# Last x chunk turned in three PSUM banks, first two feed-forward tiles split by halves across ScalarE and VectorE

## The diff under test

Five things change together.

- The last chunk's x is transposed into three banks (0, 2, 3) with a signal for each; ScalarE copies the first and third part, VectorE the middle one, and the logit matmuls of that chunk wait for one part each. The two constant matmuls ahead of these transposes become one.
- The maximum over the first three chunks' logits of the last sequence is taken apart and earlier; after the last logits only the other three chunks' are reduced.
- The transposes of the exponentials come before the matmul that spreads the maxima, and VectorE copies their result before it reduces that spread.
- The first two hidden tiles are made in halves of 256 tokens. The near halves go to banks 0 and 1 and through ScalarE (ReLU, square); the far halves share bank 3 and go through VectorE (maximum with 0, product with itself). VectorE splits all four halves. The output products of tiles 0 and 1 start when the near half is split.
- ScalarE alone copies the second half of the slot weights (before, VectorE copied two of the four pieces). TensorE's wait for all four pieces is spread over the four output banks, and its two constant matmuls there are gone. The raising and lowering of `w_out` tiles is moved two tiles later.

The diff, without the declarations of new semaphores and tiles:

```diff
@@ -326,6 +333,7 @@
         xT_ps = bank[0][:, 0:KC * L].rearrange("p (k t) -> p k t", k=KC)
         logit_ps = bank[1][0:TS, 0:L]
         fade_ps = bank[1].rearrange("p (j t) -> p j t", j=HP)
+        last_x_ps = (bank[0][:, 0:L], bank[2][:, 0:L], bank[3][0:DM_LAST, 0:L])
         last_turn = bank[3][:, 0:NC * NS].rearrange("p (c s) -> p c s", c=NC)
         turn_ps = side_bank[:, 0:NC * NS].rearrange("p (c s) -> p c s", c=NC)
         comb_ps = side_bank[:, 0:3 * P]
@@ -359,6 +367,9 @@
 
         def sw_columns(h, i):
             return slice(1024 * h + 256 * i, 1024 * h + 256 * (i + 1))
+
+        def far_place(n):
+            return slice(256 * (1 - n), 256 * (2 - n))
 
         block = ctx.enter_context(nc.Block())
 
@@ -706,7 +717,11 @@
                     act_step(b, c, half, rb=b - 1)
             for c in range(NC):
                 act_step(B - 1, c, 1, nxt=c + 1 < NC, rb=B - 2)
-            act_step(B, 0, 0, nxt=False, cur=False)
+            act.wait_ge(last_turned, 1)
+            act.activation(xT[:, 0, TRI - 1], last_x_ps[0], ACT.Copy).then_inc(last_first, 1)
+            act.wait_ge(last_turned, 3)
+            act.activation(xT[0:DM_LAST, 2, TRI - 1], last_x_ps[2], ACT.Copy).then_inc(xT_ready, 1)
+            keep_logits(B - 1, NC - 1)
             for c in range(1, NC - 2):
                 act_step(B, c, 0, nxt=False, cur=False, prev=False, rb=B - 1)
 
@@ -762,26 +777,24 @@
                     act.wait_ge(out_stored, 16 * tb)
                 act.activation(out_sb[:, sub], bank[4 + sub][:, 0:DM], ACT.Copy).then_inc(evac_act, 1)
 
-            def first_tile():
-                act.wait_ge(h_done, 1)
-                act.activation(relu_h[:, 0, 0:256], bank[0][:, 0:256], ACT.Relu).then_inc(half_relu, 1)
-                act.wait_ge(half_relu, 1)
-                act.activation(sq_h[:, 0, 0:256], relu_h[:, 0, 0:256], ACT.Square).then_inc(half_sq, 1)
-                copy_weights(1, 0)
-                copy_weights(1, 2)
-                act.activation(relu_h[:, 0, 256:512], bank[0][:, 256:512], ACT.Relu).then_inc(relu_done, 1)
-                act.wait_ge(relu_done, 1)
-                act.activation(sq_h[:, 0, 256:512], relu_h[:, 0, 256:512], ACT.Square).then_inc(sq_done, 1)
+            def near_half(n):
+                act.wait_ge(h_done, n + 1)
+                act.activation(relu_h[:, n, 0:256], bank[n][:, 0:256], ACT.Relu).then_inc(relu_done, 1)
+                act.wait_ge(relu_done, n + 1)
+                act.activation(sq_h[:, n, 0:256], relu_h[:, n, 0:256], ACT.Square).then_inc(sq_done, 1)
 
             def act_block(tb):
                 for f in range(NF):
-                    if isinstance(tb, int) and tb == 0 and f == 0:
-                        first_tile()
+                    if isinstance(tb, int) and tb == 0 and f < 2:
+                        near_half(f)
                     else:
                         relu(NF * tb + f, f % RING)
                         square(NF * tb + f, f % RING)
-                    if isinstance(tb, int) and tb == 0 and f + WO_PART < NF:
-                        raise_w_out(f + WO_PART)
+                    if isinstance(tb, int) and (tb, f) == (0, 0):
+                        for i in range(4):
+                            copy_weights(1, i)
+                    if isinstance(tb, int) and tb == 0 and WO_PART <= f + WO_PART - 2 < NF:
+                        raise_w_out(f + WO_PART - 2)
                     if f == 1 and (not isinstance(tb, int) or tb > 0):
                         evacuate(tb - 1, 0)
                         evacuate(tb - 1, 2)
@@ -903,6 +916,22 @@
                         mm = pe.matmul(logit_ps[QUAD * q:QUAD * (q + 1), :], phi_sb[rows, k], xT[rows, k, q], start=k == 0, stop=k == KC - 1)
                 if TRI - 1 in thirds:
                     mm.then_inc(logits, 1)
+
+            def turn_last_x():
+                pe.wait_ge(x_ready, STEPS)
+                pe.wait_ge(xT_ready, STEPS - 1)
+                pe.wait_ge(weights, STEPS)
+                for k, to in enumerate(last_x_ps):
+                    own = x_kept[1][:, NC - 1, P * k:min(P * (k + 1), DM)]
+                    pe.transpose(to, own, ident).then_inc(last_turned, 1)
+
+            def last_logit():
+                for k, placed in enumerate((last_first, last_middle, xT_ready)):
+                    rows = slice(0, min(P, DM - P * k))
+                    pe.wait_ge(placed, (1, 1, STEPS)[k])
+                    mm = pe.matmul(logit_ps[QUAD * (TRI - 1):QUAD * TRI, :], phi_sb[rows, k], xT[rows, k, TRI - 1],
+                                   start=k == 0, stop=k == KC - 1)
+                mm.then_inc(logits, 1)
 
             def turn_logits(rb):
                 pe.wait_ge(logits_kept, triples(rb, NC - 1))
@@ -1017,16 +1046,16 @@
                 pe_step(B - 1, c, 1, nxt=c + 1 < NC, rb=B - 2)
             pe.wait_ge(decay_exp, step_exps(B - 1, NC - 1))
             logit(B - 1, NC - 1, (0, 1))
-            stay_awake(2)
-            turn_x(B - 1, NC - 1, 1)
             stay_awake(1)
-            logit(B - 1, NC - 1, (2,))
+            turn_last_x()
+            stay_awake(1)
+            last_logit()
             stay_awake(1)
             turn_logits(B - 1)
             stay_awake(1)
+            turn_disp(B - 1)
             pe.wait_ge(merge_chain, 1)
             pe.matmul(merge_bank[0:TS, 0:TRI], fold[0:TS, 0:TS], max_apart[:, :], start=True, stop=True).then_inc(max_spread, 1)
-            turn_disp(B - 1)
             stay_awake(1)
             sum_slots(B - 1, 1, range(TRI))
             pe.wait_ge(merge_chain, 3)
@@ -1147,6 +1176,8 @@
 
                 slot = f % RING
                 n = NF * tb + f
+                if isinstance(n, int) and n == RING - 1:
+                    pe.wait_ge(far_relu, 2)
                 at_least(pe, relu_done, n + 1 - RING)
                 pe.matmul(bank[slot][:, :], sw_parts[:, P * f:P * (f + 1)], combT[:, bass.ds(TB * tb, TB)],
                           start=True, stop=True).then_inc(h_done, 1)
@@ -1154,14 +1185,16 @@
             def out_tile(tb, f):
 
                 slot = f % RING
-                halves = isinstance(tb, int) and (tb, f) == (0, 0)
+                halves = isinstance(tb, int) and tb == 0 and f < 2
                 if halves:
-                    pe.wait_ge(half_lo, 1)
+                    pe.wait_ge(half_lo, f + 1)
                 else:
                     pe.wait_ge(lo_done, NF * tb + f + 1)
                 for sub in range(NSUB):
                     if halves and sub == 2:
-                        pe.wait_ge(lo_done, 1)
+                        pe.wait_ge(lo_done, f + 1)
+                    if halves and f == 0:
+                        pe.wait_ge(sw_ready[0], 3 + sub)
                     if f == 0 and (not isinstance(tb, int) or tb > 0):
                         pe.wait_ge((evac_act, evac_vec)[sub % 2], 2 * (tb - 1) + sub // 2 + 1)
                     cols = slice(P * sub, P * (sub + 1))
@@ -1174,13 +1207,16 @@
                     elif f == NF - 1:
                         mm.then_inc(block_part, 1)
 
+            def half_tile(f, far):
+                to = bank[3][:, far_place(f)] if far else bank[f][:, 0:256]
+                return pe.matmul(to, sw_parts[:, P * f:P * (f + 1)], combT[:, 256 * far:256 * (far + 1)], start=True, stop=True)
+
             pe.wait_ge(sw_ready[0], 1)
-            hidden_tile(0, 0)
-            hidden_tile(0, 1)
+            half_tile(0, 0).then_inc(h_done, 1)
+            half_tile(0, 1)
+            half_tile(1, 1).then_inc(far_h, 1)
+            half_tile(1, 0).then_inc(h_done, 1)
             spread_weights(1)
-            stay_awake(2, bank[3])
-            for i in range(2):
-                pe.wait_ge(sw_ready[i], 4)
 
             def pe_block(tb, first=False, last=False):
                 for f in range(NF):
@@ -1265,6 +1301,28 @@
                 dve.wait_ge(max_chain, m + 3)
                 dve.tensor_copy(neg_max[:, :], neg_new[:, :]).then_inc(max_chain, 1)
 
+            def maximum_so_far():
+
+                dve.wait_ge(logits_kept, triples(B - 1, NC - 1) - 1)
+                dve.wait_ge(max_chain, 4 * (B - 1))
+                dve.tensor_reduce(neg_third[:, :], logitsT[:, 0], AX.X, ALU.max, negate=True).then_inc(near_max, 1)
+                dve.wait_ge(near_max, 1)
+                dve.tensor_tensor(neg_near[:, :], neg_max[:, :], neg_third[:, :], ALU.min).then_inc(near_max, 1)
+
+            def last_max():
+
+                m = 4 * (B - 1)
+                dve.wait_ge(logits_kept, triples(B - 1, NC - 1))
+                dve.tensor_reduce(neg_batch[:, :], logitsT[:, 1], AX.X, ALU.max, negate=True).then_inc(max_chain, 1)
+                dve.wait_ge(max_chain, m + 1)
+                dve.wait_ge(near_max, 2)
+                dve.wait_ge(disp_ready, B - 1)
+                dve.tensor_tensor(neg_new[:, :], neg_near[:, :], neg_batch[:, :], ALU.min).then_inc(max_chain, 1)
+                dve.wait_ge(max_chain, m + 2)
```

(54 more changed lines are left out.)

## The computation

```python
# attention, for each step t of a sequence
m_new = np.maximum(f_gate[:, :, t] + m, i_gate[:, :, t])
C = f_stab * C + i_stab * outer(v_t, k_t);  n = f_stab * n + i_stab * k_t
y[:, :, t] = sigmoid(o_t) * (C @ q_t) / max(abs(n . q_t), 1)
# mixture: the softmax over TOKENS needs the logits of all chunks
logits = x @ phi                          # 3072 x 32
d = softmax(logits, axis=0); slot_input = d.T @ x
slot_out[e] = np.maximum(slot_input[e] @ w1[e], 0) @ w2[e]
x = softmax(logits, axis=1) @ slot_out
# feed-forward
h = x @ w_in; r = np.maximum(h, 0); out = (r * r) @ w_out
```

## The kernel as it stood

| quantity | value |
|---|---|
| device time, median of 3 runs | 386.51 us (386.49 to 386.62) |
| the profiled execution | 386.7 us, span 385.0 us |
| TensorE (PE) busy | 366.2 us, 95% of the span |
| VectorE (DVE) busy | 236.1 us, 61% |
| ScalarE (ACT) busy | 230.3 us, 60% |
| GpSimd (POOL) busy | 81.7 us, 21% |
| share of the chain that ended last | PE 88%, DVE 4%, ACT 4%, issue 2% |
| granted TensorE clock, 40 slices | 9 (90% or more) in all |

### One profiled run, no edit

How to read it: one execution, slowest core, us unless ns; L and a number is a source line. 1 busy time by engine, 2 the same in 40 slices (tenths; PEclk the granted TensorE clock), 3 DMA queues, 4 the chain that set the end, 5 groups by cost and what they waited for, 6 DMA issues and landing times.

```text
span 385.0 us, 9592 instructions
## 1 busy us (share of the span) xinstructions
PE 366.2 (95%) x3506; PEld 309.5 (80%) x3506; DVE 236.1 (61%) x557; ACT 230.3 (60%) x459; POOL 81.7 (21%) x122
## 2 busy tenths in 40 slices
PE   2999999989998999999999999999999999999996
PEld 2687767767676866435599999999999999999996
DVE  8767568558845864620787565565565556556553
ACT  3467668567665854221587576666666656667662
POOL 7276557346644641000000000000000000000000
PEclk9999999999999999999999999999999999999999
DMA  6489798797788696989500010010001001001001
GB/s 182 109 255 302 244 256 270 209 246 245 238 218 270 211 308 196 363 281 328 202 0 3 0 70 0 2 68 0 0 17 51 0 0 68 0 0 70 2 0 68
DMA packets 28024, 51.49 MB, mean 134 GB/s; under 512 B 2868, under 2 KB 19700, under 8 KB 27732
## 3 DMA queue, kind: packets, MB, share of 16 engines
q1 hardware_dynamic: 25028, 40.49, 34.5%
q10 hardware_dynamic: 2960, 10.51, 8.5%
HBM read 46.59 MB, written 4.33 MB: 132 GB/s over the span
## 4 chain that ended last, share of the span: by engine, by line
PE 88%; DVE 4%; ACT 4%; issue 2%; ACTq 1%; DMA 1%; POOL 0%; DVEq 0%
PE heads_banks L1169 7%; PE high_banks L1171 7%; PE high_banks L1170 7%; PE high_banks L1169 7%; PE heads_banks L1170 7%; PE heads_banks L1171 7%; PE low_banks L1151 6%; PE heads_banks L853 6%; PE low_banks L832 5%; PE heads_banks L846 3%; PE high_banks L868 3%; PE low_banks L812 3%; PE low_banks L885 3%; PE low_banks L1075 2%; PE low_banks L903 2%; PE high_banks L876 2%
## 5 line engine op out<-in xcount | busy, mean ns | idle before, releaser
L752 ACT ACTIVATE relu_h<-low_banks 128x512 f32<-128x512 f32 x95 | 56.9, 599 | 60.0 <-PE low_banks L1151 59.6
L1492 DVE CAST sq_hi<-sq_h 128x512 fp32r<-128x512 f32 x95 | 40.6, 427 | 65.5 <-ACT sq_h L757 65.0
L1494 DVE TENSOR_TENSOR sq_lo<-sq_h,sq_hi 128x512 fp32r<-128x512 f32 x95 | 65.8, 692 | 3.3
L757 ACT ACTIVATE sq_h<-relu_h 128x512 f32<-128x512 f32 x95 | 60.0, 632 | 3.0
L1169 PE MATMUL heads_banks<-wo_hi,sq_hi 128*128 128x320 f32 x192 | 59.2, 308 | 0.6 <-DVE sq_lo L1494 0.4
L1171 PE MATMUL high_banks<-wo_hi,sq_lo 128*128 128x320 f32 x192 | 59.4, 309 | 0.0
L1170 PE MATMUL high_banks<-wo_lo,sq_hi 128*128 128x320 f32 x192 | 59.4, 309 | 0.0
L1169 PE MATMUL high_banks<-wo_hi,sq_hi 128*128 128x320 f32 x192 | 59.4, 309 | 0.0
L1171 PE MATMUL heads_banks<-wo_hi,sq_lo 128*128 128x320 f32 x192 | 59.3, 309 | 0.0
L1170 PE MATMUL heads_banks<-wo_lo,sq_hi 128*128 128x320 f32 x192 | 59.2, 308 | 0.0
L1211 DVE TENSOR_TENSOR att_w<-low_banks,att_w 128x512 f32<-128x512 f32 x48 | 30.9, 685 | 32.3 <-PE low_banks L832 31.6
(11 more groups left out here) (190 smaller groups left out, 551.3 us busy)
## 6 DMA issues: line engine op xcount, KB each, us to landing
w_sb<-in_w SPq DMA_DIRECT2D x8, 1280.0 KB, 11.7
w_a<-in_w ACTq DMA_DIRECT2D x16, 512.0 KB, 5.6
kv_in<-in_kv SPq DMA_DIRECT2D x24, 320.0 KB, 4.2
qk_in<-in_qk SPq DMA_DIRECT2D x24, 256.0 KB, 3.6
o_in<-in_o_gate SPq DMA_DIRECT2D x24, 160.0 KB, 4.0
out<-out_sb SPq DMA_DIRECT2D x5, 640.0 KB, 3.2
wo_raw<-in_w_out SPq DMA_DIRECT2D x4, 640.0 KB, 12.9
w_b<-in_w ACTq DMA_DIRECT2D x8, 256.0 KB, 4.8
```

The lines of the kernel that those rows point to most:

```text
L752: act.activation(relu_h[:, slot], bank[slot][:, :], ACT.Relu).then_inc(relu_done, 1)
L757: act.activation(sq_h[:, slot], relu_h[:, slot], ACT.Square).then_inc(sq_done, 1)
L1492: dve.tensor_copy(sq_hi[:, slot], sq_h[:, slot]).then_inc(hi_done, 1)
L1494: dve.tensor_tensor(sq_lo[:, slot], sq_h[:, slot], sq_hi[:, slot].bitcast(F32), ALU.subtract).then_inc(lo_done, 1)
```

## On the chip

The edit hardly moved the run time (-0.39%).

The changed kernel takes 385.32 us (median of 20, 384.49 to 387.07) where the kernel before, run beside it, takes 386.80 us (20 runs); the ratio is 0.9961 with a 95% interval of 0.9951 to 0.9972, so 1.5 us are gone. Its profiled execution took 385.22 us with a span of 383.5 us.

A forecast was written before the change was run, and what follows sets the result against it. TensorE was taken to wait, at the last x and the feed-forward start, for a chain through ScalarE and VectorE; 0.9 us plus 0.6 to 0.7 us, together about 1.55 us less, gave 384.95 us, range 384.3 to 385.8.

The forecast's parts named there:

- both chains lie on the path and their gains add: Last x and feed-forward start: TensorE waits for ScalarE and VectorE at each; both savings come off the total, about 1.55 us.
- The last x: Last x to experts: logits 0.7 us, reducing three chunks about 0.14, earlier transposes of exponentials about 0.1; sum 0.9 us.
- the logits' end: At the last x: last logit near 153.5 instead of 154.19, 0.7 us less.
- Tile 0 of the feed-forward: Feed-forward start: tile 0 should start near 190.1 instead of 190.53.
- Tile 1: Feed-forward start: VectorE, now the limit, finishes tile 1's near half near 192.4; 0.7 us less, 0.6 to 0.7 kept.
- Its own durations for the ten operations: VectorE at the feed-forward start: 0.41, 0.42, 0.28 and 0.42 us for relu, square, high and low of a half.
- The clock, named as the way to end slower: Feed-forward start: TensorE idles about a microsecond without constant matmuls, its clock falls, ending near 388 us; given little, slower 0.07.

## Afterwards

### Why the prediction was right, and what it left out

The prediction was 384.95 us against 386.51, 1.56 us less; the change took 386.80 to 385.32, 1.5 us less (ratio 0.9961, 0.9951 to 0.9972). The main cause is that TensorE waits less at two places: 0.83 us less at the last x, and 1.00 us less at the feed-forward's first two tiles (tiles 0 and 1). 191.9 us of span follow the start of tile 1's products in both profiles, so nothing of it is lost later. That sum is 1.83 us, not 1.5. Most of the rest is taken back by a fall of TensorE's clock in some executions. So the mechanism of the two gains was right, and the closeness of the total is in part luck: one gain was sized too small, and a cost was left out of the sum.

- **That both chains lie on the path and their gains add: right.** With only the edits at the last x the kernel took 385.89 us (ratio 0.9977, 0.9967 to 0.9988), with the stretch from the last x to the experts 0.82 us shorter. With only the edits at the feed-forward it took 385.53 us in its six executions at full clock, against 386.69 for the kernel before; over all twelve the gain doesn't show (386.63 us, ratio 0.9990), because in the other six the clock fell. The experts and their weights between the two places took 27.25 us in the changed kernel and 27.26 before.
- **The last x, predicted at 0.9 us: 0.83.** One constant matmul less is 0.42 us of it, shown by deleting it from the kernel before (9.02 instead of 9.44 us from the last x to the experts). The divided maximum and the new order are 0.20 us, shown by putting the old ones back. What is left, 0.21 us, goes to the three banks, for the logits come 0.85 us after the transposes instead of 1.07. The prediction had the transposes 0.16 us behind the end of x (151.75 after 151.59), and they came 0.15 us behind it (152.08 after 151.93). The small miss is in the step behind them: it put the logits' end 0.7 us earlier and they ended 0.64 us earlier. The constant matmul that still stands between transposes and logits is in the way there: in a kernel that has also `w_out`'s first quarter on GpSimd, the stretch from the last x to the experts was 0.21 us shorter without it.
- **Tile 0 of the feed-forward, predicted about 0.45 us earlier: 0.49.** Most of the reason is that VectorE no longer copies slot weights when the near half (the first 256 tokens of the tile) arrives: with the copies given to ScalarE, the wait for them spread and the two constant matmuls dropped, and nothing else changed, it was 0.55 us. The constant matmuls are little of that: put back into the changed kernel they cost tile 0 0.07 us.
- **Tile 1, predicted 0.6 to 0.7 us earlier: 1.00.** This term was mis-sized. The prediction made VectorE the limit and had it finish tile 1's near half about 4.67 us after the first hidden tile (192.4 less 187.73); it did so after 4.33, just as TensorE arrived. The prediction doesn't say how it came to 192.4. Its own durations for the ten operations, end to end from where VectorE is free, give about 4.4 us, and in the trace they overlap a little (3.67 us for the ten, whose durations add up to 3.81). Of the 1.00 us 0.36 is only the `w_out` copy of ScalarE that no longer stands before tile 1, shown by moving it alone. The other 0.64 comes from the moved slot weight copies and the far halves on VectorE together: the copies alone made tile 1's split 0.53 us later. These two were not separated further.
- **The clock, named as the way to end slower and given little: it happened, in part.** The mean granted clock of the span was below 0.997 in 6 of 20 executions of the changed kernel, and those took 386.54 us where the others took 385.01 (medians): 1.5 us more, where the prediction had 3. Of the kernel before, 6 of 66 had it. By an estimate from these counts it costs 0.46 us on average after and 0.11 before (1.2 us in 6 of 66); 1.83 less 0.35 is the 1.5 measured. The estimate is rough: at full clock the two kernels are 385.01 and 386.69 us, 1.7 apart and not 1.83.
- **What starts the fall: a late first quarter of `w_out` is enough; whether it was the start in the changed kernel is not shown.** The prediction looked for the idle time where the constant matmuls had stood, behind the first hidden tiles. In the two profiles that show a fall with the transfers in their own order (the feed-forward edits alone, and the moved copies alone), it lies ahead of the first hidden tile: VectorE had waited 1.44 and 2.00 us for the first quarter of `w_out` and then split it for 2.3 us, with the lowering of the slot weights queued behind it, and TensorE stood still for 0.82 and 1.38 us. In the seven profiles without a fall in which VectorE does this split, it waited 0.44 us at most. With that quarter's transfer moved later, and longer waits than these, the clock fell in 10 of 10 executions, with the constant matmuls or without. With the quarter split by GpSimd it fell in 1 of 24, though half of these also had one constant matmul back, and the one that fell was not profiled. Nor was any of the six of the changed kernel.
- **Whether the missing matmuls make it more frequent: likely, not settled.** Among executions with the transfers in their own order and VectorE splitting that quarter, the low clock came in 17 of 45 without these matmuls (the changed kernel, the feed-forward edits alone, the moved copies, and the changed kernel with the old maximum) and in 7 of 97 with them. But those kernels differ in more than that, and in the comparison of a single edit, constant matmuls put back into the changed kernel, it came in 0 of 6, too few to be told from 6 of 20.

### What to carry to other kernels

Where one engine's chain sets the start of a phase, look first for work in it that the phase doesn't yet need: a filler matmul, a copy for a later tile, copies for which another engine has time. Here three such pieces were worth 0.42, 0.36 and, for tile 0 alone, 0.55 us, with a few lines changed for each. Read gains of half a microsecond as distances inside a trace, because executions of one kernel spread by 2 us, and look at the granted clock of every execution before reading a median; a profile can show an execution of either kind. A large cast behind a transfer may go to an engine with nothing urgent behind it: with GpSimd doing it and three small edits the kernel took 384.76 us, ratio 0.9940 (0.9926 to 0.9955) to the kernel before, the best run here; its interval overlaps that of the changed kernel, so that it is faster than that one is not shown.

### What the runs showed of the hardware

TensorE's clock fell from 2.4 to 1.2 GHz without a long stop: in the profile of the feed-forward edits alone it was busy for 2.19 of the 4 us from 187 to 191, its longest idle stretch there was 0.82 us, and it then stayed at the lower level for about 3.4 us. In the changed kernel's own profile it was busy for 3.14 of the same 4 us and the clock stayed at 1.00. With `w_out` late it was busy for 0.85 us of 185 to 187 and 0.54 us of 187 to 189; the clock was 0.78 in the latter and 0.50 to 0.52 until 195, about 6.8 us at the lower level. Just as unexpected, a chain on VectorE runs faster than the sum of its rows: of two operations of 0.42 us each the second starts 0.34 us after the first if it doesn't depend on it (188.35 to 188.69), and 0.46 us after it if it does (187.89 to 188.35).
